# The value products of an attention head in two batches of three key blocks instead of three of two

## The diff under test

The value products of a head are no longer issued in batches of two key blocks (behind score tiles 3 and 5 of the next slot, and behind score tile 0 of the slot after that) but in two batches of three, behind score tiles 3 and 5 of the next slot. The number of products and their order are the same. The last batch, whose end releases the copy-out and the buffers, now lies half a step earlier in the order, before the turn of tile 3 in the next slot.

```diff
             def out_tiles(par, i):
 
-                for c in (2 * i, 2 * i + 1):
+                for c in range(3 * i, 3 * i + 3):
                     for h in range(2):
                         mm = pe.matmul(psV[h * D:(h + 1) * D, 0:HALF], Vp[par][:, c, :],
                                        PT[par][:, c, h * HALF:(h + 1) * HALF], start=(c == 0), stop=(c == T - 1))
...
                 if p1:
                     turn_probs(g - 1, T - 2)
 
-                if p2:
-                    out_tiles(odd, 2).then_inc(s_pvo, 1)
                 score(1)
...
                 score(5)
                 if p1:
-                    out_tiles(1 - odd, 1)
+                    out_tiles(1 - odd, 1).then_inc(s_pvo, 1)
...
             over_pairs(pe, body)
 
 
-            out_tiles(0, 2).then_inc(s_pvo, 1)
             pe.wait_ge(s_exp, T * NH - 1)
...
             out_tiles(1, 0)
             count_tokens(pe, T, 4)
-            out_tiles(1, 1)
-            out_tiles(1, 2).then_inc(s_pvo, 1)
+            out_tiles(1, 1).then_inc(s_pvo, 1)
             gather_first(pe, 0)
```

## The program it belongs to

```python
    q_assign = np.argmax(np.einsum('bhsd,hcd->bhsc', q_n, c_n), axis=-1)
    k_assign = np.argmax(np.einsum('bhsd,hcd->bhsc', k_n, c_n), axis=-1)
    mask = q_assign[:, :, :, None] == k_assign[:, :, None, :]
    scores = scale * np.matmul(q, k.transpose(0, 1, 3, 2))
    scores = np.where(mask, scores, -1000000000.0)
    scores = scores - np.max(scores, axis=-1, keepdims=True)
    attn = np.exp(scores)
    attn = attn / (np.sum(attn, axis=-1, keepdims=True) + 1e-09)
    return np.matmul(attn, v).astype(np.float32)
```

```python
    attn_out = _attn_ref(**attn_kwargs)
    x = np.ascontiguousarray(attn_out.transpose(0, 2, 1, 3)).reshape(B * S, H * D)
    x = _moe_ref(x=x, **moe_kwargs)
    return _moe2_ref(x=x, **moe2_kwargs)
```

## The kernel as it stood

| | before |
|---|---|
| median of 3 runs | 764.9 us |
| the profiled execution's time | 763.56 us |
| its span | 761.8 us |
| PE busy | 743.6 us (98%) |
| DVE busy | 413.7 us (54%) |
| ACT busy | 357.6 us (47%) |
| granted TensorE clock, mean | 0.999 |

### Its profile

One profiled execution on the slowest core, in us unless ns is written; L12 is line 12 of the kernel. 1 busy time (PEld: TensorE's weight loads), 2 busy tenths in 40 slices (PEclk: granted clock), 3 DMA queues, 4 the chain that ended last, 5 costly groups with the idle time before them and its releaser, 6 DMA issues.

```text
span 761.8 us, 12222 instructions
## 1 busy us (share of the span) xinstructions
PE 743.6 (98%) x4612; PEld 613.4 (81%) x4612; DVE 413.7 (54%) x707; ACT 357.6 (47%) x605; POOL 134.3 (18%) x131
## 2 busy tenths in 40 slices
PE   7999999999999999999999999999999999999996
PEld 7767676676766689999999999888888888888884
DVE  4655656556565568976667777854423315041330
ACT  4867777677778823665445554533122103110111
POOL 2202102022010005440000000050323304141231
PEclk9999999999999999999999999999999999999999
DMA  7864666646677218579556655340000000100001
GB/s 156 180 173 93 164 140 158 162 99 165 144 214 207 76 24 323 198 137 315 202 214 240 231 197 188 115 169 0 1 28 28 1 1 0 42 15 0 1 14 42
DMA packets 65472, 92.53 MB, mean 121 GB/s; under 512 B 33638, under 2 KB 35686, under 8 KB 65430
## 3 DMA queue, kind: packets, MB, share of 16 engines
q1 hardware_dynamic: 63126, 85.64, 39.0%
q0 software_dynamic: 2304, 6.31, 2.2%
HBM read 58.89 MB, written 12.60 MB: 94 GB/s over the span
## 4 chain that ended last, share of the span: by engine, by line
PE 59%; DMA 2%; DVE 1%; ACT 1%; issue 1%; POOL 0%; DVEq 0%
PE psS L1522 6%; PE psS L1521 6%; PE psS L1523 6%; PE psVD L1455 6%; PE psS L1435 3%; PE psS L1436 3%; PE psS L1434 3%; PE psVD L1456 3%; PE psM L1538 3%; PE psVD L1538 3%; PE psM L1539 3%; PE psVD L1539 3%; PE psVD L1540 3%; PE psM L1540 3%; DMA w_raw<-in_moe_w 2%; PE psVD L399 1%
## 5 line engine op out<-in xcount | busy, mean ns | idle before, releaser
L1085 DVE TENSOR_REDUCE neg_max<-psS 128x1 f32<-128x768 f32 x96 | 91.8, 957 | 62.3 <-PE psS L685 62.0
L1944 DVE TENSOR_SCALAR tmin<-psS,alpha_c 128x512 f32<-128x512 f32 x48 | 36.0, 751 | 148.9 <-PE psS L1523 148.7
L507 DVE TENSOR_TENSOR w_lo<-w_raw,w_hi 128x1024 fp32r<-128x1024 f32 x88 | 105.6, 1221 | 19.4 <-ACT w_hi L503 19.4
L1988 POOL TENSOR_TENSOR g_lo<-gf,g_hi 128x512 fp32r<-128x512 f32 x48 | 62.0, 1293 | 296.8 <-ACT g_hi L1683 296.7
L1683 ACT ACTIVATE g_hi<-gf 128x512 fp32r<-128x512 f32 x48 | 30.4, 632 | 163.1 <-DVE gf L1947 163.1
L894 ACT ACTIVATE PT<-psM 128x768 f32<-128x768 f32 x96 | 78.0, 813 | 52.7 <-PE psM L695 49.2
L503 ACT ACTIVATE w_hi<-w_raw 128x1024 fp32r<-128x1024 f32 x88 | 88.9, 1056 | 1.5 <-DMA w_raw<-in_moe_w 1.5
L903 ACT ACTIVATE Pq<-psS,neg_max 128x768 f32<-128x768 f32 x96 | 86.3, 899 | 1.0 <-DVE neg_max L1085 0.5
L695 PEld LDWEIGHTS psM<-ident,Pq 128*128 128x128 f32 x576 | 63.0, 141 | 27.1 <-issue 14.3
L695 PE MATMUL psM<-ident,Pq 128*128 128x128 f32 x576 | 81.0, 277 | 3.8 <-ACT PT L894 3.5
L1522 PE MATMUL psS<-y_lo,w_hi 128*128 128x512 f32 x188 | 74.4, 396 | 0.0
(11 more groups left out here) (287 smaller groups left out, 1415.8 us busy)
## 6 DMA issues: line engine op xcount, KB each, us to landing
w_raw<-in_moe_w SPq DMA_DIRECT2D x18, 2048.0 KB, 8.8
K<-Kh SPq DMA_DIRECT2D x32, 192.0 KB, 2.9
xs_slots<-zero SPq DMA_DIRECT2D x8, 768.0 KB, 5.3
w_raw<-in_moe_w_in SPq DMA_DIRECT2D x2, 2048.0 KB, 7.7
w_raw<-in_moe_w_out SPq DMA_DIRECT2D x2, 2048.0 KB, 10.5
Qn<-in_q SPq DMA_DIRECT2D x16, 192.0 KB, 3.4
Kn<-in_k SPq DMA_DIRECT2D x16, 192.0 KB, 3.8
Q<-Qh SPq DMA_DIRECT2D x16, 192.0 KB, 2.5
```

The lines of the kernel that those rows point to most:

```text
L507: eng.tensor_tensor(w_lo[slot][:, w], w_raw[slot][:, w], w_hi[slot][:, w].bitcast(F32), ALU.subtract).then_inc(done, 1)
L1085: nc.vector.tensor_reduce(neg_max[:, t:t + 1], psS[:, b:b + 2, 0:HALF], AX.XY, ALU.max, negate=True).then_inc(s_nm, 1)
```

## Forecast, written ahead of the run

The prediction took TensorE, closely followed by ScalarE's copies and exponentials, to pace the attention slots. With 2 us gained and 4 to 5 lost, 2 us or a little more in 765, it forecast 766.8 us, range 763.0 to 769.5.

## Timing with the edit

Slower: a run takes 0.71% more time than it did.

The changed kernel takes 770.77 us (median of 6 runs, 768.18 to 771.98) against 764.93 us for the kernel before (6 runs); the ratio is 1.0071, with a 95% interval of 1.0042 to 1.0100. It is slower by 5.8 us, where about 2 us had been forecast. In a second comparison it took 770.21 us against 764.94 us, again a ratio of 1.0071 (1.0048 to 1.0094).

A forecast was written before the change was run, and what follows sets the result against it.

The forecast's parts named there:

- A longer batch: Attention value products: a batch of three takes about 2.10 us against 1.44 for two, gaining 0.12 us per head, 2 us over 16.
- Even slots: Attention slots with one short copy of dots in place of the one-hots: expected to keep the gain from merging.
- Odd slots: Six or seven odd attention slots with one-hots: waiting for ScalarE returns 0.7 of 1.44 us each, losing 4 to 5 us.
- The step that failed: End of attention: a batch that filled a wait goes away, which may lose up to 1 us.
- The sum: Whole kernel: 2 us gained, 4 to 5 lost, which is 2 us or a little more, in 765.
- The other way: ScalarE's chain has more slack, waits vanish, copy-out frees sooner, only saved fill and drain remains: 762.5 us; chance of faster 0.12.
- Nothing there is expected to hide this: Behind attention: what follows doesn't change, and nothing there was expected to hide the loss of 2 us or a little more.

## Afterwards

### Why the prediction was wrong

The forecast was 766.8 us with a range of 763.0 to 769.5; the kernel took 770.8. The direction was right, the size was not. What makes the changed kernel slower is that the value products cover TensorE's waits for ScalarE in fewer places: with three batches of two in three other places (behind score tiles 3, 4 and 5) the kernel took 765.2 us, with two batches of three at the slot's start and behind tile 4 it took 768.3 (a loss of 2.1 us, when runs at the same granted clock are compared), and with smaller batches in more places than before 760.9 (2.4 us faster, compared in the same way). Where the place that is given up covers nothing, merging does no harm: with only the even heads merged the kernel took 763.9 us. Merging saves 0.14 us of fill and drain a head; a place that is given up gives back between nothing and 1.4 us. In the terms of the forecast, up to the end of attention: 2.1 us gained by merging, 3.4 us lost in the odd slots (forecast 4 to 5), 3.9 us lost in the last two slots and behind them (forecast up to 1). That comes to 5.2 us; the trace shows 4.8, since the slots 2 to 13 were 0.4 us shorter than this counting has them. With only the last four heads put back as before, 3.5 of the 4.8 us are gone in the trace, and the kernel took 764.7 us.

Point by point:

- A longer batch was taken as two more steps of 0.33 us, 2.10 us in all, so that merging saves 0.12 us a head. Right: it measured 2.09 us, against 1.44 us for the batch of two, 0.14 us a head.
- Even slots were to keep the gain. Right: 15.44 us instead of 15.62.
- Odd slots were to lose 0.7 us as ScalarE's one-hot copies, probability copies and exponentials set the pace there. The mechanism is right: with the one-hot copies alone cut to a quarter of their columns, 0.47 of the returned 0.57 us vanished, and in the kernel before the same cut moved nothing. The size was somewhat high: 0.57 us and not 0.7, in six slots, 3.4 us.
- The step that failed is the end of attention, which was put at a loss of "up to 1 us". The last two slots have neither one-hots nor dots, and only odd slots with one-hots were counted as losing. But ScalarE there does other work in the same chain (1.06 us to prepare weights, in both slots), and TensorE then waits 0.78 us for its probability copy; that this work is the reason is read from the timeline and not tested. Of the 1.44 us of each removed batch 0.94 us came back in slot 14 and 0.95 in slot 15, 1.36 behind the last score tile (where TensorE now waits 0.95 us for ScalarE's copy of the transposed tokens), and the token count started 0.64 us later because three blocks now stood ahead of it instead of two: 3.9 us that come back instead of at most 1. Net of what merging saves, the kernel lost 2.2 us from slot 14 on, where by the forecast's own terms there was to be a small gain. With only the last four heads put back as before, the kernel took 764.7 us, ratio 1.0011 (0.9992 to 1.0029); with the token count alone put back behind two blocks, its delay went away in the trace.
- The sum left that term out: 2 us gained and 4 to 5 lost make 2 to 3 us, and with the "up to 1 us" 2 to 4. The forecast of 766.8 us took the lowest of these. The other way, with only the saving left, comes to 762.9 us by its own figures, not 762.5.
- "Nothing there is expected to hide this": 0.84 us was given back, since the kernel before had waited for a weight transfer in the expert layers and the changed one, arriving later, did not.
- The clock wasn't in the forecast at all. The loss in the first profiled execution is 4.8 us up to the end of attention and 4.0 us at its end (6.4 us between the spans less 2.43 at a start that both kernels share); in a second one it is 4.9 us up to the same point. Over 72 runs of the kernel before, the time rises by 0.75 us for each 0.001 that the granted clock is lower (763.2 us at 0.997, 768.4 at 0.992). The 12 runs of the changed kernel lie 4.8 us above that line, and their mean clock of 0.9948 instead of 0.9959 makes another 0.8 us. That the line gives 4.8 and the first trace 4.0 us at its end stays unexplained. Whether the lower clock is chance or follows from the change stays open too: the two stretches in which it was seen, at the start and at the beginning of the second feed-forward layer, are the same code in both kernels. Against the change as its cause speaks that 12 runs of the changed kernel with only the token count moved had a mean of 0.9964 and still lay 4.7 us above the line.

My theory ahead of the experiments, that the batch at the slot's start is special, fell: without it, but with three places, nothing was lost. What stands is the count of places and what each one covers: about 0.55 us behind tiles 3 and 4 of an even slot, nothing at its start, 0.57 at the start of an odd slot and about 0.2 behind its tiles 3, 4 and 5. Behind tile 5 of an even slot it is some 0.4 us: in the interval itself 0.97 us of a removed batch came back, but most of that was saved at the start of the next slot (both intervals together took 0.43 us less for 0.79 us less of products).

### What to carry to other kernels

Filler work on a busy engine (here the value products, which fill TensorE's waits for ScalarE) is worth what it covers, not what it takes: before merging batches, read for each place how much of the batch's own time comes off when it is removed, over the next interval too, and compare that with the fixed cost of one more batch (here nothing to 1.4 us against 0.14 to 0.16 us). Even on an engine that is 98% busy this works in both directions: splitting a batch over one more place took 0.5% off here with no less work. Count the first and last rounds of a pipelined loop by themselves, since the helper engines do other work in them: here 3.5 of 4.8 us went away when the last four heads alone were put back. And where less than 1% is at stake, compare runs at equal granted clock: the medians alone hid a gain of 1.0 us for the even heads and a loss of 1.2 us for the kernel with the last four heads put back.

### What the runs showed of the hardware

TensorE's granted clock fell in some executions and not in others, each time behind a wait. At the start, where TensorE is idle for 1.67 to 2.49 us ahead of the first score tile, it fell in five of twelve profiled executions; the waits that it followed took 1.82 to 2.49 us, and it stayed up behind waits of 1.67 to 2.32 us, so the length of the wait alone doesn't decide. At about 490 us it fell behind waits of 1.78 and 1.80 us and not behind others of 1.80 and 1.82. It went to 0.50 of 2.4 GHz, thus to the level of 1.2 GHz, where a pair of products took 0.83 us instead of 0.51, and rose again within 3 to 7 us. One such stretch cost 1.5 us at the start of the changed kernel's first trace and 1.6 us in each of the two traces in which the second stretch was slow. With 24 idle products (whose results nothing uses) instead of 10 ahead of the first score tile TensorE didn't wait there, and both traces kept the full clock there. That such stretches make the spread of the kernel before from 763 to 768 us is likely and not shown. The start of a trace of the changed kernel at the lower level, with the wait that precedes it:

```profile
20.61 0.62 PE L682 MATMUL psS<-K,Q 112*128 112x384 f32 x2 [2.13 <-DMA K<-oh_t]
21.04 0.83 PE L685 MATMUL psS<-K,Q 96*128 96x384 f32 x2
21.80 0.85 PE L661 MATMUL psVD<-QTr,cl_now 128*32 128x384 f32 x2
```

The Trainium skill, "TensorE: Matmul & The Clock Gate" (Part 1: The HAM clock gate), says of a kernel's start that the number of products at the lower clock differs between runs of the same kernel, and calls this run-variable. The page speaks of the first products of a kernel, and here the clock fell from its full level behind a wait. The traces agree in that, at the same place, the changed kernel was at the lower clock in one execution and not in another (slot 1 began 2.43 and 0.22 us later than in the kernel before).

Behind every batch of value products, which fill only half of the array's columns, the next load of weights came 0.60 us after the last one; elsewhere the gap, where there was one, was mostly 0.15 to 0.27 us (0.57 to 0.63 at some turns, part of which the profile puts down to a wait for ScalarE). The Trainium skill's "TensorEngine Tiling (Array Packing)" (Key Properties) has it that a change of the tiling mode drains the engine; the trace agrees with that, but no run here takes the change of mode away while keeping the products.
